# Weight sums of a second layer's half made early, its low terms shared by two engines, and the short tile moved

### What does this kernel compute?

```python
def _moe2_ref(x, w_in, w_out):
    h = x @ w_in
    g = np.maximum(h, 0.0) + np.log1p(np.exp(-np.abs(h)))
    return (g @ w_out).astype(np.float32)
...
def reference(**kwargs):
    ...
    attn_out = _attn_ref(**attn_kwargs)
    x = np.ascontiguousarray(attn_out.transpose(0, 2, 1, 3)).reshape(B * S, H * D)
    x = _moe_ref(x=x, **moe_kwargs)
    return _moe2_ref(x=x, **moe2_kwargs)
```

### What does the change do?

The quarter sums of w_in for the second pass are made on GpSimd in layer 1, in buffers that attention no longer needs, stored to memory, and later loaded as a second 512 KB beside each raw group. The low parts of the weights move: all of the first pass and ten pieces of the second to VectorE, six pieces of the second to GpSimd, each at a set step; on GpSimd they and the sums of x wait for combines of set steps. The single tile of the first pass comes second in place of third, and is now made of the first 256 tokens. ScalarE's order within a step changes, and the low part of x is finished a step earlier. Semaphores, and the slots 4, 5 and 7 in which sums of weights lie, are renamed to suit.

```diff
@@ -36,7 +36,7 @@
 SINGLE = B * S // (2 * NB2)
-ORDER2 = ((0, 1, SINGLE, 2, 3), (0, 1, 2, 3, SINGLE))
+ORDER2 = ((0, SINGLE, 1, 2, 3), (0, 1, 2, 3, SINGLE))
 TILES2 = tuple((p, t) for p in range(PASSES) for t in ORDER2[p])
@@ -130,6 +130,9 @@
         up = sb("up", [P, KC, G])
+        w2_stage = [at(f"w2_stage{i}", attention + 4 * NB2 * i, [P, 4, NB2]) for i in range(PP - 1)]
+        w2_stage.append(at("w2_stage3", used[0], [P, 4, NB2]))
+        assert 4 * NB2 * (PP - 1) <= 2 * D * (CT + CW) and 4 * NB2 <= 2 * S
         qk = sb("qk", [P, 2, S])
@@ -162,6 +165,7 @@
+        w2_sums = nc.dram_tensor("w2_sums", [PP, P, 4, NB2], F32, kind="Internal").ap()
         y2_dram = nc.dram_tensor("y2_scratch", [B * S, DM], F32, kind="Internal").ap()
...
@@ -307,21 +316,50 @@
+        def token(k):
+            t = TILES2[k][1]
+            return 0 if t == SINGLE else NB2 + 2 * NB2 * t
+
+        IN_POOL = ((4, 0), (5, 0), (5, 1), (7, 0))
+        IN_DVE = tuple((q, i) for q in range(PP) for i in range(2)) + ((4, 1), (6, 0), (6, 1), (7, 1))
+        OUT_POOL = (5, 6)
+        OUT_DVE = (0, 1, 2, 3, 4, 7)
+
+        def in_lo_ready(q, part):
+            if (q, part) in IN_POOL:
+                return w2_in_lo_pool, IN_POOL.index((q, part)) + 1
+            return w2_in_lo_dve, IN_DVE.index((q, part)) + 1
+
+        def out_lo_ready(q):
+            return (w2_out_lo_pool, OUT_POOL.index(q) + 1) if q in OUT_POOL else (w2_out_lo_dve, OUT_DVE.index(q) + 1)
+
+        def w2_stage_sum(pool):
+            pool.wait_ge(w2_stage_loaded, 16 * PP)
+            for step in range(4):
+                for j, w in enumerate(w2_stage):
+                    to, one, two, op = ((3, 2, 3, ALU.add), (2, 0, 2, ALU.subtract), (0, 3, 0, ALU.subtract),
+                                        (1, 1, 0, ALU.subtract))[step]
+                    if step:
+                        pool.wait_ge(w2_staged, PP * (step - 1) + j + 1)
+                    nc.gpsimd.tensor_tensor(w[:, to], w[:, one], w[:, two], op).then_inc(w2_staged, 1)
+
         def w2_sum(pool, q):
-            w = w2_raw[:, q % PP]
-            pool.wait_ge(w2_in_loaded[q % PP], 16 * (q // PP + 1))
-            nc.gpsimd.tensor_tensor(w[:, 4], w[:, 2], w[:, 3], ALU.add).then_inc(w2_summed, 1)
+            w = w2_raw[:, q]
+            pool.wait_ge(w2_in_loaded[q], 16)
+            nc.gpsimd.tensor_tensor(w[:, 7], w[:, 2], w[:, 3], ALU.add).then_inc(w2_summed, 1)
             nc.gpsimd.tensor_tensor(w[:, 6], w[:, 0], w[:, 2], ALU.subtract).then_inc(w2_summed, 1)
             pool.wait_ge(w2_summed, 4 * q + 2)
-            nc.gpsimd.tensor_tensor(w[:, 5], w[:, 4], w[:, 0], ALU.subtract).then_inc(w2_summed, 1)
+            nc.gpsimd.tensor_tensor(w[:, 4], w[:, 7], w[:, 0], ALU.subtract).then_inc(w2_summed, 1)
             pool.wait_ge(w2_summed, 4 * q + 3)
-            nc.gpsimd.tensor_tensor(w[:, 7], w[:, 1], w[:, 5], ALU.subtract).then_inc(w2_summed, 1)
+            nc.gpsimd.tensor_tensor(w[:, 5], w[:, 1], w[:, 4], ALU.subtract).then_inc(w2_summed, 1)

         def w2_hi_in(a, q, part):
-            if part:
+            if q >= PP:
+                a.wait_ge(w2_in_loaded[q % PP], 48)
+            elif part:
                 a.wait_ge(w2_summed, 4 * q + 4)
             else:
-                a.wait_ge(w2_in_loaded[q % PP], 16 * (q // PP + 1))
+                a.wait_ge(w2_in_loaded[q], 16)
             c = slice(4 * part, 4 * part + 4)
@@ -329,25 +367,30 @@
-        def w2_lo_in(pool, q, part):
-            pool.wait_ge(w2_in_hi, 2 * q + part + 1)
-            pool.wait_ge(w2_summed, 4 * q + 4)
+        def w2_lo_in(e, q, part):
+            e.wait_ge(w2_in_hi, 2 * q + part + 1)
+            if q < PP:
+                e.wait_ge(w2_summed, 4 * q + 4)
             c = slice(4 * part, 4 * part + 4)
-            nc.gpsimd.tensor_tensor(w2_lo[:, q % PP, c], w2_raw[:, q % PP, c], w2_hi[:, q % PP, c].bitcast(F32),
-                                    ALU.subtract).then_inc(w2_in_ready, 1)
-
-        def w2_lo_out(pool, q):
-            pool.wait_ge(w2_out_hi, q + 1)
-            nc.gpsimd.tensor_tensor(w2_lo[:, q % PP, 8:WC], w2_raw[:, q % PP, 8:WC],
-                                    w2_hi[:, q % PP, 8:WC].bitcast(F32), ALU.subtract).then_inc(w2_out_ready, 1)
+            e.tensor_tensor(w2_lo[:, q % PP, c], w2_raw[:, q % PP, c], w2_hi[:, q % PP, c].bitcast(F32),
+                            ALU.subtract).then_inc(in_lo_ready(q, part)[0], 1)
+
+        def w2_lo_out(e, q):
+            e.wait_ge(w2_out_hi, q + 1)
+            e.tensor_tensor(w2_lo[:, q % PP, 8:WC], w2_raw[:, q % PP, 8:WC],
+                            w2_hi[:, q % PP, 8:WC].bitcast(F32), ALU.subtract).then_inc(out_lo_ready(q)[0], 1)

         def x2_sum(pool, k):
             x = x2_raw[k % 2]
             n = x2_sums(k)
             pool.wait_ge(x2_loaded[k % 2], x2_loads(k))
+            if k:
+                pool.wait_ge(c1_done, PP * (k - 1) + 1)
             nc.gpsimd.tensor_tensor(x[:, 4], x[:, 2], x[:, 0], ALU.subtract).then_inc(x2_summed, 1)
             pool.wait_ge(x2_summed, n + 1)
             nc.gpsimd.tensor_tensor(x[:, 2], x[:, 3], x[:, 2], ALU.subtract).then_inc(x2_summed, 1)
+            if k and k != FIRST2 + 1:
+                pool.wait_ge(g2_ready, PP * (k - 1))
             nc.gpsimd.tensor_tensor(x[:, 5], x[:, 3], x[:, 4], ALU.subtract).then_inc(x2_summed, 1)
@@ -359,6 +402,8 @@
                 a.wait_ge(x2_loaded[k % 2], x2_loads(k))
+                if k == 0:
+                    a.wait_ge(w2_sums_stored, 16 * PP)
             c = X2_PART[part]
@@ -904,13 +949,15 @@
             def x2_load(k):
-                t = 2 * NB2 * TILES2[k][1]
+                t = token(k)
                 for i in range(width(k) // NB2):
                     x = x2_raw[k % 2][:, 2 * i:2 * i + 2].rearrange("p i k t -> p (i k) t")
                     sp.dma_start(x, x2_dram[:, :, t + NB2 * i:t + NB2 * i + NB2]).then_inc(x2_loaded[k % 2], 16)

             def w2_load_in(q):
                 sp.dma_start(w2_raw[:, q % PP, 0:4], w2[q, :, 0]).then_inc(w2_in_loaded[q % PP], 16)
+                if q >= PP:
+                    sp.dma_start(w2_raw[:, q % PP, 4:8], w2_sums[q - PP]).then_inc(w2_in_loaded[q % PP], 16)
@@ -976,10 +1023,18 @@
+                    sp.wait_ge(w2_staged, 4 * PP)
+                    for j in range(PP):
+                        sp.dma_start(w2_sums[j], w2_stage[j][:]).then_inc(w2_sums_stored, 16)
                     sp.wait_ge(x_ready, KC * (TILES - 1))
-                    sp.wait_ge(ys_stored, 16 * KC * 2)
+                    sp.wait_ge(ys_stored, 16 * KC * 3)
                     x2_load(0)
                 output_store(T - 1)
+                if T == TILES - 2:
+                    sp.wait_ge(prod_used, 2 * NPROD * (TILES - 2) + NPROD)
+                    sp.wait_ge(qk_pooled, KC * (B - 1))
+                    for j in range(PP):
+                        sp.dma_start(w2_stage[j][:], w2[PP + j, :, 0]).then_inc(w2_stage_loaded, 16)
                 if T == 2:
...
@@ -1128,6 +1184,8 @@
                         score_mult(pool, T + 2, i)
+                if T == TILES - 2:
+                    w2_stage_sum(pool)
                 if x_at == NPROD:
@@ -1137,30 +1195,23 @@
                 w2_sum(pool, q)
-                w2_lo_in(pool, q, 0)
-                w2_lo_in(pool, q, 1)
-                w2_lo_out(pool, q)
-            x2_sum(pool, 1)
+            x2_sum(pool, 2)
             x2_sum(pool, 3)
             x2_sum(pool, 4)
             x2_sum(pool, 5)
-            w2_sum(pool, 4)
+            pool.wait_ge(c1_done, 18)
             w2_lo_in(pool, 4, 0)
-            w2_sum(pool, 5)
-            w2_lo_in(pool, 4, 1)
+            pool.wait_ge(c1_done, 19)
             w2_lo_in(pool, 5, 0)
+            pool.wait_ge(c1_done, 20)
             w2_lo_in(pool, 5, 1)
-            w2_sum(pool, 6)
-            w2_sum(pool, 7)
-            w2_lo_in(pool, 6, 0)
-            w2_lo_in(pool, 6, 1)
-            w2_lo_out(pool, 4)
+            x2_sum(pool, 6)
+            pool.wait_ge(c1_done, 22)
+            w2_lo_in(pool, 7, 0)
+            pool.wait_ge(c1_done, 23)
             w2_lo_out(pool, 5)
-            x2_sum(pool, 6)
-            w2_lo_in(pool, 7, 0)
-            w2_lo_in(pool, 7, 1)
+            pool.wait_ge(c1_done, 24)
             w2_lo_out(pool, 6)
-            w2_lo_out(pool, 7)
             x2_sum(pool, 7)
...
@@ -1298,6 +1349,9 @@
                 nc.scalar.activation(sp_u[:, 0:w], sp_u[:, 0:w], ACT.Exp, scale=-1.0).then_inc(exp_ready, 1)
+
+            def softplus_ln(n):
+                w = 2 * width(n // PP)
                 a.wait_ge(exp_ready, n + 1)
@@ -1335,42 +1389,32 @@
                 k, i = n // PP, n % PP
-                softplus_parts(n)
+                softplus_exp(n)
+                if n == 0:
+                    first_term(1)
+                softplus_ln(n)
                 if i == 1 and 1 <= k <= FIRST2:
                     output_copy2(k - 1)
```

(101 more changed lines are left out.)

### Where does the old version spend its time?

How to read it: one execution, slowest core, us unless ns; L and a number is a source line. 1 busy time by engine, 2 the same in 40 slices (tenths; PEclk the granted TensorE clock), 3 DMA queues, 4 the chain that set the end, 5 groups by cost and what they waited for, 6 DMA issues and landing times.

```text
span 918.5 us, 15694 instructions
## 1 busy us (share of the span) xinstructions
PE 881.2 (96%) x6259; PEld 824.4 (90%) x6259; DVE 636.9 (69%) x790; ACT 520.4 (57%) x1027; POOL 492.6 (54%) x248
## 2 busy tenths in 40 slices
PE   9999999999999999999999879999997879999998
PEld 6788999999999999999999779889886769899986
DVE  4687767677665766644133977768888897988765
ACT  6566545545546454454566666566676556566553
POOL 8689978786884849852378600320759760300000
PEclk9999999999999999999999989999999989999999
DMA  9753152422223231000231201120232311220202
GB/s 303 224 207 127 44 161 84 135 84 74 78 74 132 83 104 29 21 27 1 75 136 46 75 22 46 46 92 26 75 130 92 115 47 54 84 92 24 93 12 81
DMA packets 33352, 79.35 MB, mean 86 GB/s; under 512 B 2832, under 2 KB 16144, under 8 KB 33280
## 3 DMA queue, kind: packets, MB, share of 16 engines
q1 hardware_dynamic: 33280, 78.36, 25.7%
HBM read 64.19 MB, written 14.16 MB: 85 GB/s over the span
## 4 chain that ended last, share of the span: by engine, by line
PE 82%; POOL 8%; issue 5%; DVE 3%; ACT 1%; DMA 1%; DVEq 0%; POOLq 0%; ACTq 0%
PE bank L788 21%; PE bank L837 20%; PE bank L1760 17%; PE bank L1697 14%; PE bank L1721 3%; PE bank L413 2%; POOL prod L589 2%; POOL w_lo L336 1%; PE bank L683 1%; POOL w_lo L866 1%; PE bank L731 1%; DVE sp_u L1626 1%; PE bank L610 1%; POOL w_lo L341 1%; PE bank L756 1%
## 5 line engine op out<-in xcount | busy, mean ns | idle before, releaser
L589 POOL TENSOR_TENSOR prod<-sc,vt 128x1344 f32<-128x1344 f32 x42 | 134.8, 3235 | 58.8 <-DVE sc L577 50.2
L826 DVE TENSOR_TENSOR g_lo<-bank,g_hi 128x288 fp32r<-128x288 f32 x128 | 58.2, 456 | 153.1 <-ACT g_hi L821 153.0
L788 PE MATMUL bank<-x_hi,w_hi 128*128 128x288 f32 x508 | 154.5, 304 | 3.7 <-DVE g_lo L826 3.6
L1697 PE MATMUL bank<-x_hi,w_hi 128*128 128x256 f32 x448 | 131.3, 293 | 24.8 <-issue 19.0
L837 PE MATMUL bank<-g_hi,w_hi 128*128 128x288 f32 x512 | 151.4, 296 | 0.0
L837 PE MATMUL bank<-g_hi,w_lo 128*128 128x288 f32 x512 | 151.0, 295 | 0.0
L837 PE MATMUL bank<-g_lo,w_hi 128*128 128x288 f32 x512 | 150.9, 295 | 0.0
L788 PE MATMUL bank<-x_lo,w_hi 128*128 128x288 f32 x508 | 150.2, 296 | 0.0
L788 PE MATMUL bank<-x_hi,w_lo 128*128 128x288 f32 x508 | 150.1, 295 | 0.0
L543 POOL TENSOR_TENSOR prod<-qt,kt 128x1344 f32<-128x1344 f32 x42 | 130.5, 3118 | 23.3 <-DVE sc L550 19.8
L1697 PE MATMUL bank<-x_lo,w_hi 128*128 128x256 f32 x448 | 130.6, 292 | 0.0
(11 more groups left out here) (136 smaller groups left out, 2134.1 us busy)
## 6 DMA issues: line engine op xcount, KB each, us to landing
w_raw<-in_w SPq DMA_DIRECT2D x32, 512.0 KB, 4.6
x_raw<-x_scratch SPq DMA_DIRECT2D x18, 512.0 KB, 4.6
qk<-in_qk_grp SPq DMA_DIRECT2D x12, 576.0 KB, 4.7
kt<-in_k_loc SPq DMA_DIRECT2D x7, 960.0 KB, 5.0
vt<-in_v_loc SPq DMA_DIRECT2D x7, 960.0 KB, 4.7
vg<-in_v_grp SPq DMA_DIRECT2D x16, 320.0 KB, 3.4
x_scratch<-ys SPq DMA_DIRECT2D x32, 144.0 KB, 3.0
y_scratch<-y SPq DMA_DIRECT2D x18, 256.0 KB, 2.2
```

Source lines behind the costliest of these rows:

```text
L589: nc.gpsimd.tensor_tensor(dst, pb, win, ALU.mult).then_inc(prod_ready[m % 2], 1)
L788: last = nc.tensor.matmul(h_ps[f % 2][:, 0:NT], w[:, f, wc], x[:, T % 2, kc], start=(kc == 0 and i == 0), stop=(kc == KC - 1 and i == 2))
L826: nc.vector.tensor_tensor(g_lo[:, f % 2], h_ps[f % 2][:, 0:NT], g_hi[:, f % 2].bitcast(F32), ALU.subtract).then_inc(g_ready, 1)
L1697: last = nc.tensor.matmul(to, wp[:, w, wi, wc], xp[x][:, xi, c], start=(c == 0 and j == 0), stop=(c == 1 and j == 2))
```

### What were the times without the change?

| what | before |
|---|---|
| time, median of three (lowest, highest) | 919.37 us (918.37, 920.59) |
| profiled execution: time, span | 920.31 us, 918.5 us |
| TensorE busy | 881.2 us, 96% |
| VectorE busy | 636.9 us, 69% |
| ScalarE busy | 520.4 us, 57% |
| GpSimd busy | 492.6 us, 54% |
| granted TensorE clock, mean | 0.985 |
| read from memory, written | 64.19 MB, 14.16 MB |

### What happened to the run time?

| | before | after |
|---|---|---|
| median of four (lowest, highest) | 919.3 us (918.37, 920.59) | 890.35 us (888.95, 892.28) |
| span of the profiled execution | 918.5 us | 890.5 us |
| from layer 2's first in-product to the end, in the profile | 425.6 us | 394.7 us |

A forecast was written before the change was run, and what follows sets the result against it. The prediction took TensorE to bound layer 2. From 919.4 us it took off 24.5 around the change of passes and 2.5 at layer 2's start, added 3 of new waits: 895.4, say 896 us, between 891 and 903.

The forecast's parts named there:

- The bound: In layer 2, TensorE was said to set the time, with in-products of 5.03 us and out-products of 5.47 us in turn.
- 24.5 were forecast: Between 609.63 and 880.65 us, around the change of passes: 24.5 us lost against full pace, nearly all expected back.
- the forecast's 17.2 us of plain waits: Part of the 24.5 us lost between 609.63 and 880.65 us: TensorE standing still ahead of the in-products.
- two terms: At layer 2's start, 2 to 3 us won back; at the hand-over and where VectorE is crowded, some 3 us lost.
- The first twelve steps were to give back 2 to 3 us: Start of layer 2, before 600 us: of 7.6 us waited, only this returns, as five 1.44 us VectorE pieces fall between combines.
- 3 us were set against new waits: Some 3 us of loss expected where the short tile hands over to a double one and where VectorE is crowded.
- 24 forecast: Whole kernel: the forecast's net gain in us, from 24.5 and 2.5 won less 3 of new waits.
- The mechanism: Around the change of passes, GpSimd making sums and low parts of weights in turn was said to hold TensorE, once 6.28 us.
- The slower case: Layer 2: VectorE falls behind TensorE at eleven more pieces (15.8 us), waits at the change of passes stay; about 930 us; slower 0.04.

### Why was the prediction right in direction and just outside its range?

**Main cause of the 29 us.** TensorE's waits in layer 2 were nearly all waits for a VectorE that delivered late. (An in-product is a step's x @ w_in, an out-product its second product, a combine VectorE's sum of half products.) In the kernel before, the long ones (4.76, 1.90, 5.56 and 6.28 us, each ahead of a tile's first in-product) end 0.1 us after VectorE's last low piece of x, and half-clock products follow three of them. These four are 18.5 of the 24.8 us that TensorE stood ahead of in-products of double tiles; in the changed kernel 2.2 us are left. The change lets VectorE be in time by two means. It makes that piece one step earlier: put back alone, the changed kernel takes 901.6 us (ratio to before 0.9799 against 0.9686, some 10 us); made earlier alone in the kernel before, it gives some 10 us (909.8 us, ratio 0.9896). And it takes GpSimd's work from beside VectorE: 24 idle subtractions on GpSimd, which nobody waits for and which raised its busy time in layer 2 from 64.2 to 109.7 us, cost 14 us when added to the changed kernel. The two overlap, so their sizes can't be added to 29. Of the 19 us or so that the earlier piece alone does not give, no run separates GpSimd's share from that of ScalarE's new order and of the short tile.

**The bound.** That TensorE bounds layer 2 with 5.03 + 5.47 us per step, and that waits around the change of passes can be won back, was right. With the thirteenth of the 40 steps (step 12) as the border, and with 5.4 us taken off the later part because the new order leaves two out-products of a double tile (5.47) where two short ones (2.75) stood, the part from step 12 on fell from 308.9 us to 290.6 - 5.4 = 285.2, by 23.7 us; 24.5 were forecast. (Of the forecast's 17.2 us of plain waits 0.5 ended at the stretch's first in-product, so 16.7 lie within it.)

**The wrong step: two terms mis-sized.** The first twelve steps were to give back 2 to 3 us, since five weight pieces come onto VectorE there. They took 116.7 us before and 104.1 + 5.4 = 109.5 after, 7.2 us less. The five pieces did lie between the first combines, but four of them took 1.22 us and one 1.76 (1.44 was forecast), while in the kernel before GpSimd's pieces and sums had stretched two VectorE instructions there to 3.3 us and three more to some 2.2; and the wait of 4.76 us at step 4, with the 7.8 us in-product behind it (5.03 at full pace), went too. And 3 us were set against new waits where the short tile hands over and VectorE is crowded: at the hand-over to the double tile 0.4 us was seen, and 4.3 us of waits in all between 490 and 600 us, already counted in the 7.2; from 600 us on TensorE waits for nothing until the 1.1 us at the end that it had before. The sum by measured terms is 23.7 + 7.2 = 30.9 us, against 24 forecast. In the profiled execution layer 2 began 2.9 us later (495.8 in place of 492.9): the mean granted clock was 0.95 and 0.96 between 40 and 80 us and 0.94 between 100 and 130, where the kernel before shows one fall, 0.91 between 80 and 100, all of it long ahead of the first changed instruction. Over the six other kernels profiled this start lay between 490.9 and 496.1 us, so it varies from run to run.

**The mechanism was named wrongly in the main.** The forecast read "GpSimd makes sums and low parts one after the other, and TensorE stands still" off a chain of waits that runs over GpSimd, and counted the wait of 6.28 us to it. That wait ended 0.1 us after VectorE's low piece of x, not after a weight; the chain reaches TensorE elsewhere, at 733.75 us. With the sums back on GpSimd in layer 2 the changed kernel takes 895.6 us (some 4 us slower), with six more low pieces on GpSimd 896.2 us (some 5 us), and in both TensorE waits for VectorE's combine, not for a weight. In these kernels GpSimd costs time by stretching VectorE. A weight piece on GpSimd beside a VectorE instruction makes that 3.38 us long in place of 1.23, so VectorE loses 2.15 us to be spared 1.2.

What was right in it is smaller. In the kernel before, a sum of x that stood behind weight pieces in GpSimd's queue held VectorE for 2.63 us, ahead of a TensorE wait of 2.98 us. And with the low piece of x made earlier and nothing else, the longest wait that is left (3.96 us) goes back to a weight's sum on GpSimd, by way of ScalarE: its high part waited 3.56 us for the sum, and a copy that VectorE's combine needs stood behind it. With the weights' sums back on GpSimd in the otherwise changed kernel, which keeps ScalarE's new order, this wait does not return.

The Trainium skill, SBUF — State Buffer, "SBUF: two separate sides", states this rule: a VectorE instruction with two inputs in SBUF and a GpSimd instruction that reads SBUF share a pair of ports as an exclusive lock, and the second to start blocks until the first has ended. The trace agrees: the VectorE instruction that starts 0.1 us behind a 2.41 us piece ends 1.07 us after it, and the combines, which read one input from PSUM, stay at 0.68 us beside GpSimd's work.

**The slower case** (VectorE falls behind with its eleven pieces, 930 us) did not come: VectorE was busy 18.48 of 20 us from 680 to 700 us, with TensorE at 20.00.

**Open.** Making the short tile second is worth 3 us by the medians (894.5 us with it third), with intervals that overlap. What the move of the first pass's low pieces and ScalarE's new order are worth by themselves was not tried.

### What carries over to other kernels?

When the chain of waits runs over a slow engine, look for the instruction that ends just before the waiting engine starts; here it was 0.1 us, and on another engine. Before moving elementwise work to GpSimd to relieve VectorE, look at VectorE's durations beside it: where they go from 1.2 to 3.3 us, the relief costs more than the work. A piece that the next stage needs first belongs a step ahead of the deadline in an in-order queue: moving one by a step was worth 10 us here.

### What did the runs show that was not expected?

- GpSimd work that nothing depends on made the kernel 1.52% slower.
- The stretch goes both ways: the idle subtractions of 128x512 took 7.97 us for four beside VectorE's work, while x's sums of the same size ran in 1.3 us each where VectorE left them alone.
- Long waits were paid for twice: behind 6.28 us of wait the in-product took 7.50 us, with a mean granted clock of 0.83 between 740 and 760 us (part at 2.4 GHz, part at 1.2), and behind 2.98 us it took 6.55, while behind the wait of 1.90 us in the same kernel it took 5.22.
